# First MLP layer of a fused attention, mixture and MLP kernel in 2x2 blocks with seven block products

**Trace summary.** One profiled execution on the slowest core, in us unless ns is written; L12 is line 12 of the kernel. 1 busy time (PEld: TensorE's weight loads), 2 busy tenths in 40 slices (PEclk: granted clock), 3 DMA queues, 4 the chain that ended last, 5 costly groups with the idle time before them and its releaser, 6 DMA issues.

```text
span 528.2 us, 10690 instructions
## 1 busy us (share of the span) xinstructions
PE 502.7 (95%) x3900; PEld 437.1 (83%) x3900; DVE 229.7 (43%) x526; ACT 206.8 (39%) x462; POOL 48.8 (9%) x62
## 2 busy tenths in 40 slices
PE   0899999999999999999979999999999999999995
PEld 0789988879888888888868898887888888888884
DVE  6886464652523232232275736555353223232320
ACT  0575237661422222222258713666342222222222
POOL 5785100000000000000310000000000000000004
PEclk9999999999999999999999999999999999999998
DMA  8796000100112212127555400001002212121103
GB/s 226 205 229 174 1 1 2 41 2 1 40 48 73 78 41 79 40 79 211 130 173 125 140 17 0 3 3 40 2 3 78 78 42 79 40 79 55 64 2 119
DMA packets 25197, 37.56 MB, mean 71 GB/s; under 512 B 14529, under 2 KB 15041, under 8 KB 25153
## 3 DMA queue, kind: packets, MB, share of 16 engines
q1 hardware_dynamic: 22656, 31.15, 21.2%
q0 software_dynamic: 864, 3.22, 2.0%
q10 hardware_dynamic: 1632, 2.62, 1.3%
HBM read 33.83 MB, written 3.15 MB: 70 GB/s over the span
## 4 chain that ended last, share of the span: by engine, by line
PE 92%; DVE 3%; DMA 1%; issue 1%; ACT 1%; SPq 0%; POOL 0%; POOLq 0%; PEldq 0%
PE ps L857 25%; PE ps L858 23%; PE ps L859 23%; PE ps L922 5%; PE ps L814 3%; PE ps L909 3%; PE ps L841 3%; PE ps L851 2%; PE ps L827 1%; DMA kT<-in_k_cols 1%; PE ps L938 1%; DVE k_win L578 1%; PE ps L930 1%; PE ps L817 1%; DVE probs L571 1%
## 5 line engine op out<-in xcount | busy, mean ns | idle before, releaser
L857 PE MATMUL ps<-q_hi,ff_hi 128*128 128x512 f32 (+1 forms) x256 | 86.4, 338 | 0.2
L858 PE MATMUL ps<-q_lo,ff_hi 128*128 128x512 f32 (+1 forms) x256 | 86.4, 337 | 0.0
L858 PE MATMUL ps<-h_lo,ff_hi 128*128 128x256 f32 (+1 forms) x256 | 86.4, 337 | 0.0
L857 PE MATMUL ps<-h_hi,ff_hi 128*128 128x256 f32 (+1 forms) x256 | 86.2, 337 | 0.0
L859 PE MATMUL ps<-q_hi,ff_lo 128*128 128x512 f32 (+1 forms) x256 | 86.0, 336 | 0.0
L859 PE MATMUL ps<-h_hi,ff_lo 128*128 128x256 f32 (+1 forms) x256 | 86.0, 336 | 0.0
L716 DVE SCALAR_TENSOR_TENSOR h_lo<-ps,h_hi 128x512 fp32r<-128x512 f32 x64 | 35.7, 558 | 79.3 <-ACT h_hi L466 79.3
L466 ACT ACTIVATE h_hi<-ps 128x512 fp32r<-128x512 f32 x64 | 31.4, 491 | 92.6 <-PE ps L859 92.6
L857 PEld LDWEIGHTS ps<-q_hi,ff_hi 128*128 128x128 f32 x256 | 48.6, 190 | 5.9 <-issue 0.5
L857 PEld LDWEIGHTS ps<-h_hi,ff_hi 128*128 128x128 f32 x256 | 48.6, 190 | 5.3
L859 PEld LDWEIGHTS ps<-q_hi,ff_lo 128*128 128x128 f32 x256 | 48.5, 189 | 5.3
(11 more groups left out here) (132 smaller groups left out, 867.2 us busy)
## 6 DMA issues: line engine op xcount, KB each, us to landing
stage<-in_w_ff SPq DMA_DIRECT2D x32, 512.0 KB, 3.7
v_win<-in_v_rows SPq DMA_DIRECT2D x24, 195.0 KB, 3.2
kT<-in_k_cols SPq DMA_DIRECT2D x8, 400.0 KB, 5.7
q_bd<-in_q_tiles SPq DMA_DIRECT2D x48, 64.0 KB, 4.0
value_buf<-in_v_cols SPq DMA_DIRECT2D x8, 384.0 KB, 7.0
out_t<-out_sb ACTq DMA_DIRECT2D x4, 512.0 KB, 2.8
stage<-in_w_in POOLq DMA_DIRECT2D x4, 386.0 KB, 4.8
stage<-in_w_out POOLq DMA_DIRECT2D x2, 256.0 KB, 4.8
```

The lines of the kernel that those rows point to most:

```text
L857: mm(out, w_hi, x_hi, start=start, stop=False, skip_group_check=True)
L858: mm(out, w_hi, x_lo, start=False, stop=False, skip_group_check=True)
```

**Starting point.**

| | us |
|---|---|
| median of 3 runs (lowest to highest) | 530.58 (530.21 to 531.9) |
| span of the profiled execution | 528.2 |
| TensorE matmul (PE) busy | 502.7 (95%) |
| VectorE (DVE) busy | 229.7 (43%) |
| ScalarE (ACT) busy | 206.8 (39%) |
| GpSimd (POOL) busy | 48.8 (9%) |

**Task.**

```python
# attention (8 heads), then a mixture of 4 attention experts, give x: (2, 768, 512); then
def _moe2_ref(x, U, V, w_ch1, w_ch2):
    xt = x.transpose(0, 2, 1)
    h = xt @ U @ V
    u = x + h.transpose(0, 2, 1)                    # (2, 768, 512)
    ch = np.maximum(u @ w_ch1, 0.0) @ w_ch2         # w_ch1 (512, 2048), w_ch2 (2048, 512)
    return (u + ch).astype(np.float32)
```

**Change tried.** Tiles are taken in pairs q = 0 to 7. Pair 0 is computed as before (`first_hidden`). For pairs 1 to 7 the product u @ w1 is cut into 2x2 blocks: input channels in halves of 256, the pair's two tiles, and tokens in halves of 384. Seven block products (Winograd's form of Strassen's algorithm) take the place of eight. Each is 2 chunks x 3 matmuls of 384 columns. The products P2 and P7, P4, P5 and P3 accumulate in PSUM onto P1, P6 and so on.

- GpSimd makes four sums of weight blocks for each pair (256 columns each), and two of the four sums of token blocks, once for each batch; VectorE makes the other two.
- ScalarE copies u to SBUF once more, and copies P1 for each pair.
- VectorE does five additions of 384 columns for each pair (`post_add`). Three of the four quarters of the pair's hidden tiles then come from SBUF and not from PSUM.
- w1 comes by one DMA for a pair and w2 by two. The buffers of w2, of odd pairs' w1 and of the weight sums lie in `value_buf`, so that the load of `vT` for the next batch waits for the last split of w2 (before, for `g_done`). The weight loads after the first start after `g_done` of their batch.
- `mlp_out` is unchanged in its products, and comes between the seven products in parts of 12 matmuls.

```diff
-            def hidden(b, m, s, first=False):
...
+            def times(b, q, to, block, hi, lo, start):
+                for k in range(2):
+                    c = slice(P * k, P * k + P)
+                    last = three(bank(to, 0, TH), w1_hi[:, block, c], w1_lo[:, block, c], hi[:, k, :], lo[:, k, :],
+                                 start and k == 0, k == 1)
+                last.then_inc(prod_done, 1)
...
+            def mlp_pair(b, q, s, first=False):          # tensor
+
+                pe.wait_ge(w2_ready, w2_part(b, q, 0))
+                pe.wait_ge(h_ready, quarter(b, q, -2 if first else -1))
+                mlp_out(b, q, 1 - s, 1, 0)
+
+                pe.wait_ge(w1_ready, w1_part(b, q, 8))
...
+                    pe.wait_ge(post_made, post(b, q, 0))
+                times_u(b, q, 6, A11, 0, 0, True)
...
+                times_t(b, q, 7, S2, T2, True)
+                mlp_out(b, q, 1 - s, 1, 1)
+
+                pe.wait_ge(p1_copied, b * (NQ - 1) + q)
+                times_u(b, q, 6, A12, 1, 0, False)
+                pe.wait_ge(post_made, post(b, q, U2))
...
+                times_t(b, q, 7, S3, T3, False)
+                pe.wait_ge(w2_ready, w2_part(b, q, 1))
+                pe.wait_ge(h_ready, quarter(b, q, 0))
+                mlp_out(b, q, 1 - s, 0, 0)
+
+                pe.wait_ge(post_made, post(b, q, U3))
...
+                times_t(b, q, 7, A22, T4, False)
+                pe.wait_ge(w1_ready, w1_part(b, q, 9))
+                pe.wait_ge(h_ready, quarter(b, q, 1))
...
+                times_t(b, q, 6, S1, T1, True)
+                mlp_out(b, q, 1 - s, 0, 1)
+
+                pe.wait_ge(post_made, post(b, q, C22))
+                times_u(b, q, 6, S4, 1, 1, False)
...
-                hidden(b, 0, 0, first=True)
-                hidden(b, 1, 1)
-                mlp_out(b, 0, 0)
-                with pe.Fori(0, (NM - 4) // 2) as j:
...
+                first_hidden(b, 1)
+                first_hidden(b, 0)
+                mlp_pair(b, 1, 1, first=True)
+                mlp_pair(b, 2, 0)
+                with pe.Fori(0, (NQ - 4) // 2) as j:
+                    mlp_pair(b, j * 2 + 3, 1)
+                    mlp_pair(b, j * 2 + 4, 0)
+                mlp_pair(b, NQ - 1, 1)
                 last_out(b)
...
+            def mlp_pair(b, q, s, last=False):           # scalar
+                copy_p1(b, q)
+                w2_high(b, q, 0)
+                relu_part(b, q, s, 1)
+                if not last:
+                    w1_high(b, q + 1, 1 - s, 0)
+                relu_part(b, q, s, 2)
+                if not last:
+                    w1_high(b, q + 1, 1 - s, 1)
+                relu_part(b, q, s, 3)
+                relu_part(b, q, s, 4)
+                w2_high(b, q, 1)
+                if not last:
+                    w1_high(b, q + 1, 1 - s, 2)
...
+            def mlp_pair(b, q, s, last=False):           # vector
+                post_add(b, q, U2)
+                w2_low(b, q, 0)
+                low_part(b, q, s, 1)
+                post_add(b, q, U3)
+                if not last:
+                    w1_low(b, q + 1, 1 - s, 0)
+                post_add(b, q, C21)
+                post_add(b, q, C22)
+                low_part(b, q, s, 2)
+                low_part(b, q, s, 3)
+                if not last:
+                    w1_low(b, q + 1, 1 - s, 1)
+                post_add(b, q, C12)
+                low_part(b, q, s, 4)
+                w2_low(b, q, 1)
+                if not last:
+                    w1_low(b, q + 1, 1 - s, 2)
```

More of the change, by code:

```diff
@@ L35 @@
 TA, TB = 512, S - 512
+TH = S // 2
+NQ = NM // 2
 NEG = -float(2 ** 33)
@@ L45 @@
 QUADS = UNITS // 4
+A11, A12, A22, S2, S3, S1, S4 = range(7)
+A21 = S2
+T2, T3, T4, T1 = range(4)
+PRODUCTS = 7
+POSTS = 5
+P1, P6, P2, P7, P4, P5, P3 = range(1, 8)
+U2, U3, C21, C22, C12 = range(1, 6)
 def tile_pair(u):
@@ L129, in build @@
         top = sb("top", [P, NI], F32)
[L130 to L134, removed]
+        gate_buf = k_win[:, 0, :, :].rearrange("p c k -> p (c k)")
+        shifted, exps, rank = (gate_buf[:, 24 * n:24 * n + 24].rearrange("p (i e) -> p i e", i=NI) for n in range(3))
+        wins, ties = (gate_buf[:, 96 * n:96 * n + 96].rearrange("p (i e f) -> p i e f", i=NI, e=E) for n in (1, 2))
         gate = sb("gate", [P, NI, E], F32)
@@ L149, in build @@
         v_stage = out_sb[:, 0, :]
+        win_stage = [out_sb[:].rearrange("p c s -> p (c s)")[:, S + CIN * n:S + CIN * n + CIN] for n in range(2)]
         yT_hi, yT_lo = xT_hi, xT_lo
+        hid_hi = (h_hi, k_hi)
+        hid_lo = (h_lo, k_lo)
+        p1, u2, u3 = (probs[:].rearrange("p a s -> p (a s)")[:, TH * n:TH * n + TH] for n in range(3))
+        c21 = probs[:].rearrange("p a s -> p (a s)")[:, 3 * TH:4 * TH]
+        c22, c12 = (probsT[:, 0, TH * n:TH * n + TH] for n in range(2))
+        u_sb = out_sb
+        t_sum = kT[:].rearrange("p c s -> p (c s)")[:, 0:4 * S].rearrange("p (n c t) -> p n c t", n=4, c=2)
+        t_hi = xT_hi[:].rearrange("p c s -> p (c s)").rearrange("p (n c t) -> p n c t", n=4, c=2)
+        t_lo = xT_lo[:].rearrange("p c s -> p (c s)").rearrange("p (n c t) -> p n c t", n=4, c=2)
         uT_hi = q_hi[:].rearrange("p a t q -> p (a t q)").rearrange("p (c s) -> p c s", c=KC)
@@ L201, in build @@
         stage_loaded = [sem(f"stage_loaded{s}") for s in range(2)]
+        w2_loaded = [sem(f"w2_loaded{s}") for s in range(2)]
         first_loaded = [sem(f"first_loaded{s}") for s in range(2)]
@@ L269, in _, with load_w1 @@
                                      ).then_inc(vwin_loaded[s], 16)
[L270 to L274, removed]
+                def load_w1(q):
+                    sp.wait_ge(w1_ready, w1_part(b, q, 3))
+                    sp.dma_start(stage[q % 2][:], w_ff[q, :, 0:1024]).then_inc(stage_loaded[q % 2], 16)
+                load_w1(0)
+                sp.wait_ge(g_done, b + 2)
+                for q in range(NQ):
+                    if q + 1 < NQ:
+                        load_w1(q + 1)
+                    for i in range(2):
+                        sp.wait_ge(w2_ready, w2_part(b, q, i))
+                        sp.dma_start(w2_stage[:, i, :], w_ff[q, :, 1024 + 512 * i:1536 + 512 * i]
+                                     ).then_inc(w2_loaded[i], 16)
         @block.gpsimd
@@ L358, in _, with weight_sums, a, add @@
             pool.sem_inc(out_free, 1)
-            with pool.Fori(0, B) as b:
-                pool.wait_ge(hidden_done, b * (2 * NM) + 2 * NM)
+            SSTEPS = 3
+            sum_step = sem("sum_step")
+            def weight_sums(b, q, s):
+                def a(n):
+                    return stage[s][:, 256 * n:256 * n + 256]
+                def add(out, x, y, op):
+                    nc.gpsimd.tensor_tensor(w1_sums[:, out - S2, :], x, y, op).then_inc(sum_step, 1)
+                base = b * (SSTEPS * (NQ - 1)) + (q * SSTEPS - SSTEPS)
+                pool.wait_ge(stage_loaded[s], stage_value(b, q, s))
+                if isinstance(q, int) and q == 1:
+                    pool.wait_ge(w1_ready, b * (3 * NQ) + 6)
+                else:
+                    pool.wait_ge(w1_ready, w1_part(b, q, 6))
+                add(S1, a(0), a(3), ALU.add)
+                add(S3, a(1), a(0), ALU.subtract)
+                pool.wait_ge(sum_step, base + 1)
+                add(S2, w1_sums[:, S1 - S2, :], a(1), ALU.subtract)
+                pool.wait_ge(sum_step, base + 3)
+                nc.gpsimd.tensor_tensor(w1_sums[:, S4 - S2, :], a(2), w1_sums[:, 0, :], ALU.subtract
+                                        ).then_inc(sums_ready, 1)
+            with pool.Fori(0, B) as b:
+                weight_sums(b, 1, 1)
+                pool.wait_ge(u_copied, b * len(u_parts) + len(u_parts))
+                nc.gpsimd.tensor_tensor(t_sum[:, T3], u_half(1, 1), u_half(0, 1), ALU.subtract).then_inc(t34_made, 1)
+                pool.wait_ge(t12_made, b * 2 + 2)
+                nc.gpsimd.tensor_tensor(t_sum[:, T4], u_half(1, 0), t_sum[:, T2], ALU.subtract).then_inc(t34_made, 1)
+                pool.wait_ge(t_hi_made, b * 4 + 2)
+                nc.gpsimd.tensor_tensor(t_lo[:, T3], t_sum[:, T3], t_hi[:, T3], ALU.subtract).then_inc(t34_ready, 1)
+                pool.wait_ge(t_hi_made, b * 4 + 3)
+                nc.gpsimd.tensor_tensor(t_lo[:, T4], t_sum[:, T4], t_hi[:, T4], ALU.subtract).then_inc(t34_ready, 1)
+                with pool.Fori(0, (NQ - 2) // 2) as j:
+                    weight_sums(b, j * 2 + 2, 0)
+                    weight_sums(b, j * 2 + 3, 1)
+                pool.wait_ge(prod_done, product(b, NQ - 1, P3))
                 pool.sem_inc(opening, 1)
@@ L461, in relu, with w1_high_direct @@
[L461 to L466, removed]
+            def w1_high_direct(b, part):
+                if part == 0:
+                    act.wait_ge(stage_loaded[0], stage_value(b, 0, 0))
+                    nc.scalar.activation(w1_hi[:, A11:A22 + 1, :], stage[0][:, 256:1024].rearrange(
```

(170 more changed lines are left out.)

135 lines of the change are left out of this document (83 added, 52 removed).

**Estimate beforehand.** TensorE alone was taken to set the MLP's pace (busy 50.00 of 50 us), other engines' new work staying in its shadow. The sum was 530.6 - 14.7 + 1.5 = 517.4 us, predicted as 517 us, range 514 to 523 us.

**Effect.** The kernel now needs 0.95% more time.

The change makes the kernel slightly slower: 535.26 us (534.71 to 535.99, 4 runs) against 530.39 us; ratio 1.0095, 95% interval 1.0078 to 1.0112. The forecast was 517 us.

A forecast was written before the change was run, and what follows sets the result against it.

The forecast's parts named there:

- Saving on TensorE: In the MLP, seven products of 384-column matmuls take 7.4 us instead of 8.4 us: 1.05 us less per pair, 14.7 us in all.
- Hand-overs inside a pair: Added work fits in TensorE's shadow: VectorE some 9 of 15.8 us, tightest hand-over 2.2 us under 2.5 us, GpSimd's sums 2.6 us.
- I leave 1.5 us in all for the first pair of each batch ... and for the later load of the next batch's values: Allowance of 1.5 us added to the time for both batches' first pairs and the later value load together.
- First pair: First pair of each batch's MLP, where ScalarE and VectorE also make token sums and splits; its cost shares the 1.5 us allowance.
- The later load: Later load of the next batch's values; its cost shares the 1.5 us allowance, with no size of its own.
- The strongest way to the other side: VectorE's queue, slowed by GpSimd's sums or semaphores, makes TensorE wait 1.4 us in each of 14 steps: 535 us; slower given 0.06.

**Why the prediction was wrong.**

The forecast was 517 us; measured were 535.26 us, against 530.39 us before. The saving of 14.1 us is there and is lost in two places: about 14.7 us in the first pair of tiles of the two batches' MLPs together, and 4.35 us where the loop over batches turns. The main cause is the first: there GpSimd's work on the token sums holds up VectorE's splits of weights, for which TensorE waits. With that work of GpSimd's left out the kernel took 520.6 us.

- **Saving on TensorE: right.** The prediction took 1.05 us less for a pair and 14.7 us in all, from the start-to-start times of 256 and 512 columns. The trace has 15.71 us for a pair against 16.72 us: 1.01 us, 14.1 us in 14 pairs.
- **Hand-overs inside a pair: right.** It held that VectorE, ScalarE and GpSimd fit in a pair's shadow. Between 200 and 250 us TensorE is busy for 50.00 us with VectorE at 25.48 us. GpSimd's four sums took 2.95 us a pair and not the 2.6 us forecast, which cost nothing.
- **"I leave 1.5 us in all for the first pair of each batch ... and for the later load of the next batch's values": this step failed**, in both of its parts. It was an allowance with no row behind it, and some 18 to 19 us stood in its place. The prediction added up each engine's work by itself; that VectorE and GpSimd could hold each other up at the point where TensorE waits, and what the later load would fall onto, it did not work out. With both costs taken away the time came to 517.8 us, close to the forecast, but for another kernel than the one forecast.
- **First pair: 7.3 us in each batch, where the prediction had under 1.5 us for both.** GpSimd makes two of the four sums of token blocks and their low parts there, each 1.85 to 2.5 us long, while VectorE's splits of weights stand on TensorE's path. A VectorE operation with two operands in SBUF and a GpSimd operation on SBUF don't run side by side here: a split of 768 columns that takes 0.95 us alone took 2.55 us. The Trainium skill, "GPSIMD Engine Reference", section "8. Key points", says that GpSimd shares its SBUF interfaces with VectorE, with contention for "DVE instructions in a 2-port perf mode or with two SBUF inputs"; the trace agrees, and shows each held operation ending 0.55 to 0.82 us behind GpSimd's end. TensorE waited 0.9 and 4.2 us and then ran 3.0 us at its lower clock level. With GpSimd's four operations left out the kernel took 520.6 us, 14.7 us less, though VectorE had as much work; with all of them on VectorE instead, and the next batch's values loaded early, it took 517.8 us.
- **The later load: 3 to 4 us, out of the same allowance.** The loads of the next batch's values moved from 247 to 262 us, onto the turn of the loop, where TensorE and ScalarE begin the program's next round. With the DMA queues full (share 1.08) ScalarE stood 5.34 us instead of 2.04 us, without a wait that the profile names. In the kernel before, the late load alone lengthened the turn by 2.7 us and the time by 1.8 us; in the kernel after, loading early again shortened the turn and the batch ahead of it by 3.1 us together and the time by 3.2 us. So the load's price is about the same in both. The turn's remaining 1 us in the kernel after lies behind ScalarE's stand, where TensorE's granted clock was 0.50 to 0.73 from 272 to 278 us. Why ScalarE stands stays open: that the engines wait for instructions at that point fits, but no row shows what "issue" waits for. (The DMA view lists a few packets of a kind "instruction" at the turn, but not the engine that they are for.)
- **The strongest way to the other side named the right neighbour in the wrong place.** It had VectorE slowed by GpSimd's sums in every pair, 1.4 us in each of 14, and came to 535 us. In the steady pairs GpSimd's sums of weight blocks (231.22 to 234.17 us in one pair) fall where VectorE is idle or adds from PSUM, and cost TensorE nothing; what costs is one pair in a batch, where all engines have extra work at once. That its 535 us is the measured number is luck: it was met by another sum.

**What to carry to other kernels.**

A saving in a loop's body is read well from start-to-start times; what loses it is the prologue, where the same engines have their steady work and one-time work at once. Write that stretch down operation by operation, with the engines that share a path counted as one, before an allowance is made for it. Work on an idle GpSimd isn't free beside a VectorE whose operands both lie in SBUF: an operation of 1.85 us on GpSimd made one on VectorE longer by 1.66 us (2.62 us instead of 0.96 us), more than the whole operation would have cost on VectorE (0.95 us). And when a buffer is reused, see what load its new owner moves, and onto what.

**What the runs showed of the hardware that was not expected.**

- Between VectorE (two SBUF operands) and GpSimd, in every pair of overlapping operations read here one waited for the other to end, and it goes both ways: GpSimd's sum took 2.23 us instead of 1.85 us behind a VectorE operation, and a plain copy of 768 columns 1.60 us, where a cast of that size took 0.83 us. A VectorE operation with one operand in PSUM beside a busy GpSimd kept its 0.68 us.
- The profile counts such a hold as busy time. VectorE's 65.6 us more of busy time in the kernel after are partly waiting, about 12 us in the four held operations of each batch; a sign on the page is a group's mean above what its shapes take alone (926 ns for splits of 512 and 768 columns, which took 690 and 950 ns in the steady pairs, with more of the shorter), and then single rows show it.
- The length of TensorE's pause doesn't tell alone whether its clock falls. At the turn of the loop a pause of 1.98 us in the kernel before left the granted clock at 1.00, one of 1.92 us in the kernel that still had two token operations on GpSimd and loaded the values early (521.9 us) was followed by 0.61, and one of 2.50 us in that with none there (517.8 us) left it at 1.00. Busy time by stretch at the turn of these last two kernels, in this order:

```profile
265.00:268.00 3.00, 2.35 (x10) 2.24 (x11) 0.71 (x1) 1.05 (x1) 0.74 (x1) 0.61 0.38 142
```
```profile
263.00:266.00 3.00, 2.35 (x18) 2.06 (x18) 2.70 (x8) 1.51 (x2) 0.68 (x1) 1.00 0.26 99
```
